# Sums of four values laid out as 128 and 16 keys, and the first feed-forward product placed one step later

### What is the reference?

```python
def sm_attn(qq, kk, vv):
    s = scale * np.matmul(qq, kk.transpose(0, 1, 3, 2))
    s = s - np.max(s, axis=-1, keepdims=True)
    a = np.exp(s)
    a = a / (np.sum(a, axis=-1, keepdims=True) + 1e-09)
    return np.matmul(a, vv)
# B, H, S, D = 4, 8, 576, 64; factor 4, so Sd = 144
q_d = q.reshape(B, H, Sd, factor, D).mean(axis=3)
k_d = k.reshape(B, H, Sd, factor, D).mean(axis=3)
v_d = v.reshape(B, H, Sd, factor, D).mean(axis=3)
out_up = np.repeat(sm_attn(q_d, k_d, v_d), factor, axis=2)
# out_local: the same softmax at full length, only where |i - j| < factor
attn = out_up + out_local
# then, with x of 2304 tokens x 512:
xn = x / rms * rms_g
y = silu(xn @ w_gate) * (xn @ w_val) @ moe_w_out      # 512 -> 1536 -> 512
out = np.maximum(y @ w_in, 0.0) ** 2 @ w_out          # 512 -> 2048 -> 512
```

### What does the change do?

The 144 summed keys are laid out as 128 and 16 instead of 72 and 72. The first call of `fours_of_values` writes both 64-key halves of the bank, three matmuls each, the halves issued in turn; the second call is one matmul into the upper half. That is seven matmuls for a group where there were eight. The upper half of the second part holds the 16 keys, and its lower half of `vd` is set to zero once; the second transpose therefore takes 80 keys (64 of them already counted, now against zeros), and `down_values` contracts over 128 and 80 rows. The first call of group 0 now waits for all of its values. The first feed-forward product moves from step 34 to 35, its copy from 34 to 36.

```diff
-HK = SD // 2
+K0, K1 = 128, SD - 128
-FPAD = 2 * FSTEP
+FPAD = 4 * FSTEP
-PRODUCT_AT = (34, 36, 36, 38, 38, 39, 40)
-COPY_AT = (34, 37)
+PRODUCT_AT = (35, 36, 36, 38, 38, 39, 40)
+COPY_AT = (36, 37)
...
@@ take_turned (ScalarE)
-    src = turned_bank(st)[0:HK, 0:128 * NQ].rearrange("p (a h q) -> p a h q", a=NQ, h=2)
-    nc.scalar.copy(pdT[:, n % 2, kt], src[:, :, :, 0:QD]).then_inc(te_done, 1)
+    rows = slice(0, (K0, 64 + K1)[kt])
+    src = turned_bank(st)[rows, 0:128 * NQ].rearrange("p (a h q) -> p a h q", a=NQ, h=2)
+    nc.scalar.copy(pdT[rows, n % 2, kt], src[:, :, :, 0:QD]).then_inc(te_done, 1)
@@ set-up (VectorE)
+    for x in range(2):
+        nc.vector.memset(vd[x][0:64, 1], 0.0)
@@ keep_fours (VectorE)
-    nc.vector.tensor_copy(vd[b % 2][:, kt], VF[0:HK, :].rearrange("p (x c) -> p x c", x=2)).then_inc(vd_done, 1)
+    rows = (slice(0, 128), slice(64, 128))[kt]
+    nc.vector.tensor_copy(vd[b % 2][rows, kt],
+                          VF[rows, :].rearrange("p (x c) -> p x c", x=2)).then_inc(vd_done, 1)
@@ transposes (TensorE)
-    last = nc.tensor.transpose(bank[0:HK, 128 * a:128 * a + 128],
-                               pd[:, n % DRING, a, HK * kt:HK * kt + HK], ident[:, :])
+    k0, rows = ((0, K0), (64, 64 + K1))[kt]
+    last = nc.tensor.transpose(bank[0:rows, 128 * a:128 * a + 128],
+                               pd[:, n % DRING, a, k0:k0 + rows], ident[:, :])
@@ fours_of_values (TensorE)
-    if kt == 0:
-        pe.wait_ge(fours_done, 6)
-    else:
-        pe.wait_ge(v_in[b], 16 * v_loads(V_PARTS[1], NL))
+    pe.wait_ge(fours_done, 6)
+    pe.wait_ge(v_in[b], 16 * v_loads(V_PARTS[1], NL))
...
-    for rows, k, units in ((halves[0], HK * kt, range(2 * kt, 2 * kt + 3)),
-                           (halves[1], HK * kt + 64, range(2 * kt + 2, 2 * kt + 3))):
-        for u in units:
-            c = FPAD + k - FSTEP * u
-            last = mm(VF[rows, :], fours[:, c:c + 64], vwin[b % 2][:, u].rearrange("p x c -> p (x c)"),
-                      start=(u == units[0]), stop=(u == units[-1]), skip_group_check=True)
+    for rows, u, k in (((0, 0, 0), (1, 2, 64), (0, 1, 0), (1, 3, 64), (0, 2, 0), (1, 4, 64)),
+                       ((1, 4, K0),))[kt]:
+        c = FPAD + k - FSTEP * u
+        first, end = ((0, 2), (2, 4))[rows]
+        last = mm(VF[halves[rows], :], fours[:, c:c + 64], vwin[b % 2][:, u].rearrange("p x c -> p (x c)"),
+                  start=(u == first or kt == 1), stop=(u == end), skip_group_check=True)
@@ down_values (TensorE)
-    last = mm(output_bank(g)[halves[h], 0:SD], vd[group_of(g) % 2][:, kt, x, c:c + D],
-              pdT[:, n % 2, kt, :, h, :], start=(kt == 0), stop=(kt == 1))
+    last = mm(output_bank(g)[halves[h], 0:SD], vd[group_of(g) % 2][rows, kt, x, c:c + D],
+              pdT[rows, n % 2, kt, :, h, :], start=(kt == 0), stop=(kt == 1))
```

More of the change, by code:

```diff
@@ L166, in fused_kernel @@
         sb("pad0", [128, 3504], stack=att)
-        vd = [sb("vd0", [HK, 2, 2, GC], stack=att), None]
-        fours = sb("fours", [128, 5 * FSTEP], stack=att)
+        vd = [sb("vd0", [128, 2, 2, GC], stack=att), None]
+        fours = sb("fours", [128, FPAD + 128], stack=att)
         qd = [sb("qd0", [128, NH, SDP], stack=att), None]
         kd = [sb("kd0", [128, NH, SD], stack=att), None]
-        sb("pad1", [128, 2779 - NH * (SDP + SD)], stack=att)
+        sb("pad1", [128, 2680 - NH * (SDP + SD)], stack=att)
         qs[1] = sb("qs1", [128, NH, SW], stack=att)
@@ L176, in fused_kernel @@
         vwin[1] = sb("vwin1", [128, NL, 2, GC], stack=att)
-        vd[1] = sb("vd1", [HK, 2, 2, GC], stack=att)
+        vd[1] = sb("vd1", [128, 2, 2, GC], stack=att)
         prob = sb("prob", [128, SRING, NC // 2, 2 * KW + 2], stack=att)
@@ L180, in fused_kernel @@
         pd = sb("pd", [128, DRING, NQ, SD + 2], stack=att)
-        pdT = sb("pdT", [HK, 2, 2, NQ, 2, QD], stack=att)
+        pdT = sb("pdT", [128, 2, 2, NQ, 2, QD], stack=att)
         mxl = sb("mxl", [128, SRING, NC], stack=att)
```

### What did one profiled run look like?

One profiled execution on the slowest core, in us unless ns is written; L12 is line 12 of the kernel. 1 busy time (PEld: TensorE's weight loads), 2 busy tenths in 40 slices (PEclk: granted clock), 3 DMA queues, 4 the chain that ended last, 5 costly groups with the idle time before them and its releaser, 6 DMA issues.

```text
span 945.6 us, 17674 instructions
## 1 busy us (share of the span) xinstructions
PE 922.6 (98%) x6152; PEld 828.7 (88%) x6152; DVE 629.3 (67%) x913; ACT 427.5 (45%) x1043; POOL 576.7 (61%) x623
## 2 busy tenths in 40 slices
PE   7999999999999999999999999999999999999998
PEld 5766778999989999989999988898989898989896
DVE  6867846688985678885555786667865455845443
ACT  3675656544466434465444465343533233423231
POOL 4467648787887867777667774656464445544420
PEclk9999979999999999999999999999999999999999
DMA  9741012222112111111111221212021101030101
GB/s 277 212 148 34 2 57 58 88 68 58 54 30 62 45 45 45 45 45 45 46 46 45 90 67 46 89 45 68 24 95 40 45 23 46 23 112 23 46 0 68
DMA packets 54288, 59.27 MB, mean 63 GB/s; under 512 B 5640, under 2 KB 46008, under 8 KB 54200
## 3 DMA queue, kind: packets, MB, share of 16 engines
q1 hardware_dynamic: 52616, 56.96, 19.6%
q10 hardware_dynamic: 1584, 1.18, 0.5%
HBM read 53.40 MB, written 4.72 MB: 61 GB/s over the span
## 4 chain that ended last, share of the span: by engine, by line
PE 78%; DVE 3%; issue 1%; ACT 1%; POOL 0%; DMA 0%; ACTq 0%; DVEq 0%
PE bank L1527 43%; PE bank L1582 21%; PE bank L1557 14%; DVE xs L1137 1%; ACT wst L765 0%; DVE vt L1172 0%; POOL wst L635 0%; DVE prod L1178 0%; PE bank L1537 0%; DVE wst L1144 0%; ACT xs L799 0%; DMA out_dram<-xT 0%; DVE gt L1172 0%; DVE wo L1247 0%; ACT xT L874 0%
## 5 line engine op out<-in xcount | busy, mean ns | idle before, releaser
L1527 PE MATMUL bank<-xs,wst 128*128 128x384 f32 x2520 | 504.6, 339 | 8.7 <-issue 3.9
L1527 PEld LDWEIGHTS bank<-xs,wst 128*128 128x128 f32 x2520 | 442.1, 189 | 33.3 <-issue 13.3
L635 POOL TENSOR_TENSOR wst<-wraw,wst 128x256 fp32r<-128x256 f32 x240 | 227.5, 967 | 147.0 <-ACT wst L765 145.7
L1582 PE MATMUL bank<-wo,gs 128*128 128x512 f32 x864 | 218.4, 393 | 1.4 <-ACT xT L874 0.8
L1557 PE MATMUL bank<-hb,wo 128*128 128x512 f32 x864 | 189.0, 336 | 1.3 <-DVE hb L1220 1.3
L1582 PEld LDWEIGHTS bank<-wo,gs 128*128 128x128 f32 x864 | 160.4, 188 | 29.8 <-DVE gs L1241 1.1
L1557 PEld LDWEIGHTS bank<-hb,wo 128*128 128x128 f32 x864 | 146.0, 188 | 9.9 <-issue 1.6
L1172 DVE TENSOR_TENSOR vt<-u,bank 128x384 f32<-128x384 f32 x120 | 66.3, 552 | 125.8 <-PE bank L1527 125.5
L765 ACT CAST wst<-wraw 128x256 fp32r<-128x256 f32 x360 | 123.4, 407 | 3.5 <-PE bank L1527 1.2
L618 POOL TENSOR_TENSOR wraw<-wraw,stage 128x256 f32<-128x256 f32 x60 | 50.6, 843 | 91.5 <-DMA wraw<-w_dram 91.0
L827 ACT ACTIVATE sig<-gt 128x384 f32<-128x384 f32 x72 | 37.8, 527 | 124.8 <-DVE gt L1172 123.7
(11 more groups left out here) (115 smaller groups left out, 994.4 us busy)
## 6 DMA issues: line engine op xcount, KB each, us to landing
wraw<-w_dram SPq DMA_DIRECT2D x180, 128.0 KB, 2.3
stage<-w_dram SPq DMA_DIRECT2D x60, 128.0 KB, 2.1
woraw<-w_dram SPq DMA_DIRECT2D x28, 256.0 KB, 3.0
out_dram<-xT SPq DMA_DIRECT2D x18, 256.0 KB, 2.9
vwin<-v_dram SPq DMA_DIRECT2D x32, 128.0 KB, 7.8
kp<-k_dram SPq DMA_DIRECT2D x3, 1152.0 KB, 8.5
qs<-q_dram SPq DMA_DIRECT2D x3, 1152.0 KB, 11.2
kp<-k_dram SPq DMA_DIRECT2D x2, 448.0 KB, 7.2
```

What stands on the lines that cost most here:

```text
L635: nc.gpsimd.tensor_tensor(b[:, 1, :], w_source(w, p), b[:, 0, :].bitcast(fp32), ALU.subtract).then_inc(wlp_done, 1)
L1527: last = mm(XY[s % 2][:, 0:HC], wst[:, u % 2, p, pw, 128 * k:128 * k + 128], xs[:, p, px, k, :], start=(p not in CONTINUES and i == 0 and ...
L1582: last = mm(ACC[t][:, :], gs[:, v % 2, m, px, 128 * t:128 * t + 128], wo[:, 2 * j + m, pw, :], start=(j == 0 and n < 18 and i == 0), stop= ...
```

### What were the times without the change?

| | |
|---|---|
| time, median of 3 runs | 947.86 us (947.07 to 948.17) |
| the profiled execution, its own time | 947.32 us |
| its span | 945.6 us |
| mean granted TensorE clock over the span | 0.993 of full speed |
| TensorE matmul busy | 922.6 us (98%) |
| VectorE, ScalarE, GpSimd busy | 629.3, 427.5, 576.7 us |
| chain that ended last | PE 78%, of which the feed-forward lines L1527, L1582 and L1557 hold 43, 21 and 14% |

### What did the forecast say?

TensorE was taken to bound the attention where the sums of four run. Groups 1 to 3 give 5.2 us, group 0 about 0.9 us, the moved product about 0.4 us: 6.5 us less, 941.4 us, between 936.5 and 945.0.

### Did it help?

Change in run time: -0.66%.

The changed kernel takes 940.77 us (median of 4 runs, 940.26 to 941.64) against 947.64 us before (4 runs), 6.87 us less; the ratio is 0.9934, 95% interval 0.9915 to 0.9953. The profiled execution spans 939.4 us where it was 945.6 us.

The account below looks back on a forecast made before the run.

Parts of the forecast that it names:

- The halves overlap when they are issued in turn: Sums of four on TensorE: all three pairs of matmuls overlap, so the new first call lasts 2.8 to 3.0 us.
- A saving of 1.75 us a group: Sums of four: first call like an old one, second about 0.85 us, against twice 2.79 us; saves about 1.75 us.
- All of it on the path in groups 1 to 3, half in group 0: Attention sums: groups 1 to 3 give 5.2 us; group 0, early and partly paced by loads, about 0.9 us.
- transposes cost the same: Attention on TensorE: transposes and value products keep their column counts, so they should cost the same.
- The move gives 0.4 us, and the half clock behind the gap stays: End of attention: TensorE's 3.85 us idle gap shrinks by only about 0.4 us; clock of 0.50 from 120 to 130 us stays.
- If the clock stays up, up to about 5 us more: After TensorE's idle gap: if a smaller gap lets the clock stay up, up to about 5 us more is gained.
- The way to the slower side: no overlap, the first call 5.1 us, 950 us: Sums of four: six matmuls in series, 5.1 us; a group loses 0.4 us; 950 us; slower by over 0.2%: chance 0.05.
- The wait for all of group 0's values: First call of group 0's sums: a wait of about 1 us, counted in the slower case of 950 us.

### Why was the prediction right, and where a term was off?

The main cause of the gain is the shorter summing of values on TensorE, which bounds the attention: before, each group's two calls took 2.79 us each; now they take 2.79 and 1.07 us, and the work behind the four groups' sums runs 5.37 us earlier. With only the sums changed the kernel took 941.92 us, 5.65 us below the 947.57 us of before in the same comparison and at about the same granted clock; that is most of the whole 6.87 us. The predicted 941.4 us was 0.6 us above the measured 940.77 us.

*The halves overlap when they are issued in turn.* Right, and shown: six matmuls in 2.79 us, as long as the old call with three in one half and one in the other, so about the time of three in a row. With the same seven matmuls but the three of the lower half ahead of the three of the upper, the first call took 3.70 us and the kernel 943.31 us. The Trainium skill, TensorEngine Tiling (Array Packing), section "Tiling Modes", says that different tiles can load weights and multiply in parallel; by that, two 64-column tiles with equal work cost what one costs, and the trace agrees for the issue in turn: two more matmuls in the second half left the call at 2.79 us. How much of the overlap is had depends on the order of issue, 2.79 us in turn and 3.70 us not in turn. One detail of the reasoning was off without changing the sum: the old lone upper matmul was taken to overlap the third lower one, but in the trace it runs beside the second (both start at 49.2 us).

*A saving of 1.75 us a group.* The size of the calls was right. In group 2 the next instruction came 2.72 us after the start of a call before; now it comes 2.73 us after the start of the first and 1.00 us after that of the second. That is 2 x 2.72 - 2.73 - 1.00 = 1.71 us in this group and, with the same call lengths in the others, 6.8 us in four.

*All of it on the path in groups 1 to 3, half in group 0.* Forecast were 5.2 + 0.9 = 6.1 us; the traces show 0.95, 1.35, 1.62 and 1.45 us for groups 0 to 3 (each read at the first call of the next group, the last at the 384-wide fp32 matmul that spreads the norms), 5.37 us of the 6.8 us: group 0 came out as forecast, groups 1 to 3 gave 4.4 us instead of 5.2 us. Of the 1.5 us that did not reach the path, two parts that the traces show make about 1.1 us. TensorE now waits where it did not: 0.45 us behind the second call of group 0, and 0.27 us for a ScalarE copy in group 1. And the step "transposes cost the same" was slightly off: two turned parts of 128 and 80 keys last 0.88 us where two of 72 lasted 0.85 us, 0.12 us a group of four units and about 0.4 us in the three groups whose summed units are done before the place where the 5.37 us are read. The rest is not accounted for. One unit's transposes, before and after:

```profile
59.76 0.85 PE L1435 MATMUL bank<-ident,pd 128*72 128x128 f32 x6
```

```profile
57.44 0.88 PE L1441 MATMUL bank<-ident,pd 128*128 128x128 f32 x6
```

*The move gives 0.4 us, and the half clock behind the gap stays.* The move is the first feed-forward product placed at step 35, and the gap is TensorE's idle time at the end of the attention. The mechanism of the gap was right: TensorE waits 3.54 instead of 3.85 us, and the clock falls to the half in every trace. By the medians the move gave more than that: putting the product and its copies back cost 1.15 us (941.92 against 940.77 us), and in the traces the stretch from the last transposes before the gap to unit 1's first products lasts 25.86 us with the product at step 34 and 24.30 us at step 35. What lies beyond the gap goes with the time at the half clock, 13.6 us in the first trace and 10.2 us in the second, and this time was the part that the forecast held fixed. It differs between executions of one kernel. With the move alone and a mean granted clock of 0.992 two runs took 947.38 and 947.48 us, against a median of 947.72 us for the six runs of the kernel before at that clock: about 0.3 us, the gap by itself. A mean clock of 0.996 or more was found in 11 of 18 runs of the three kernels with the product at step 35 and in 3 of 21 runs of the three with it at step 34. So the full clock tends to return sooner with the new order; that the order causes it, and what in it would, these runs do not settle. With the product back at step 34 and only the copies left late the median was 942.49 us, but one run, at 0.998, took 940.15 us.

*If the clock stays up, up to about 5 us more.* The clock did not stay up in any trace. What a higher clock is worth can be seen in the kernel before: two runs at a mean clock of 0.998 took 943.64 and 943.94 us where the eleven others took 946.98 to 948.94 us, about 4 us.

*The way to the slower side: no overlap, the first call 5.1 us, 950 us.* It did not happen, and 5.1 us was too much even for the wrong order: three and then three took 3.70 us, because part of them overlapped all the same. The wait for all of group 0's values cost nothing: its first call starts at 17.24 us, before at 17.23 us.

The two misses nearly cancel: 0.7 us less than forecast from the sums, about 0.8 us (by the medians) to 1.2 us (in the traces) more from the move. That the total came within 0.6 us is luck in that part, since the surplus of the move hangs on the clock.

### What carries over to other kernels?

Where a matmul fills only 64 columns of the array, give both halves equal work and issue them in turn: here six matmuls then took the 2.79 us that three and one had taken, and the same six in another order took 3.70 us. Split a contraction by what the array can do side by side, even when the parts become unequal (128 and 16) and some zeros are multiplied; here the transposes of a unit grew by only 0.03 us for it. Where an engine must wait, put the work that is ready sooner ahead of the work that is ready later; here the gap shrank by only 0.3 us. Before a difference of 1 us between two kernels is put down to the change, compare the granted clocks of their runs.

### What did the runs show that was not expected?

After an idle stretch of 3.5 to 3.9 us TensorE's granted clock fell from 1.00 to 0.50 in all six traces, but how long it stayed there differed: 13.6 to 13.7 us in the three with the first product at step 34 (before, the sums alone, the late copies), and 10.2, 6.8 and 6.8 us in the three with the product at step 35 (the whole change, the move alone, the halves not in turn). That is one execution of each; the mean clock of the other runs, 0.992 to 0.998 for one and the same kernel, shows that the time at the half also changes from one execution to the next. TensorE was busy for nearly all of these stretches (9.44 of 10 us from 120 to 130 us before), and what decides when the full clock returns was not settled. The stretch from the last transposes before the gap to unit 1's first products was 25.5 to 26.1 us long in the first three and 23.2 to 24.3 us in the others.

Three matmuls into one half followed by three into the other took 3.70 us, 0.91 us more than the same six in turn. In turn, three pairs take 2.73 us up to the next instruction, about 0.91 us a pair, so the call not in turn lasts as long as four. The single records of the trace show why it is not five: in the call that starts at 47.95 us the first upper matmul starts at 48.86 us, beside the second lower one (48.85 us) and ahead of the third (49.71 us), which the program issues before it. So two of the three pairs overlap, and only the last upper matmul runs alone. The kernel before did the same: its lone upper matmul started at 49.22 us, ahead of the third lower one at 50.07 us. VectorE's copy of the bank, which waits for the whole call, still started only at 51.15 us, after the end of the last lower matmul (51.09 us, 2.79 us after the call's start). Starts can thus leave the program's order when the two matmuls write different halves; how far ahead TensorE reaches was not tried.
